# In the first tile, the second tile's attention four steps further back, with the loads in that order

## The edit

In the first tile alone (`before` is false there) the steps of the attention of the second tile are counted from `g = f - 4`: q is transposed at steps 4 to 6 instead of 0 to 2, `k_times_v(3)` stands at step 5 instead of 1, q times kv at 5 to 7 instead of 1 to 3, the squares, the norm and the scaling of the rows four steps later too. On ScalarE `dense_high` now stands ahead of the attention's evacuations of its step. SyncE issues dense piece 3, k and v, dense piece 4, and then q of the second tile, where it had q first and dense piece 4 last. The transposes of x into the dense layer stay at steps 13 to 15.

```diff
--- before.py
+++ after.py
@@ -294,6 +294,10 @@
         def nxt(i, c):
             return (i, c + 1) if c < 2 else (i + 1, 0)
 
+        def attention_at(before):
+
+            return 0 if before else 4
+
         def over_tiles(engine, tile):
 
 
@@ -370,10 +374,11 @@
             sp.dma_start(rows[N:N + 1, 0:DM].rearrange("o (p n) -> p (o n)", n=META),
                          meta[0:DM // META, 0, :]).then_inc(small_in, 16)
             sp.dma_start(rows[N:N + 1, DM:DM + META], padmeta[:, :]).then_inc(small_in, 16)
-            load_q(0, 1)
             load_dense(3)
             load_kv(3, 1, 1)
-            for f in range(4, FC):
+            load_dense(4)
+            load_q(0, 1)
+            for f in range(5, FC):
                 load_dense(f)
 
             def tile(i, c, before=True, ahead=True, kv=False):
@@ -686,18 +691,19 @@
                         y_evacuate(t - 1, m)
                 for f in range(FC):
                     step(i, c, f)
-                    if ahead and f == 0:
-                        qT_evacuate(a, 0)
-                    if not before and f == 1:
-                        kv_evacuate(3, 1, 1)
+                    g = f - attention_at(before)
                     if not before and f + 2 < FC:
                         dense_high(f + 2)
-                    if ahead and f in (1, 2):
-                        o_evacuate(a, f - 1)
-                        qT_evacuate(a, f)
-                    if ahead and f == 3:
+                    if ahead and g == 0:
+                        qT_evacuate(a, 0)
+                    if not before and g == 1:
+                        kv_evacuate(3, 1, 1)
+                    if ahead and g in (1, 2):
+                        o_evacuate(a, g - 1)
+                        qT_evacuate(a, g)
+                    if ahead and g == 3:
                         o_evacuate(a, 2)
-                    if ahead and f == 5:
+                    if ahead and g == 5:
                         root(a)
                     if kv and f in (7, 11):
                         half = (f - 7) // 4
@@ -992,16 +998,17 @@
 
                 for f in range(FC):
                     step(i, c, f)
-                    if ahead and f in (1, 2, 3):
-                        squares(a, f - 1)
+                    g = f - attention_at(before)
+                    if ahead and g in (1, 2, 3):
+                        squares(a, g - 1)
                     if before and f in (1, 3, 5):
                         yT_copy(t - 1, (f - 1) // 2)
                     if before and f in (2, 4, 6):
                         parts_copy(t - 1, (f - 2) // 2)
-                    if ahead and f == 5:
+                    if ahead and g == 5:
                         normalise(a)
-                    if ahead and f in (6, 7, 8):
-                        scale_rows(a, f - 6)
+                    if ahead and g in (6, 7, 8):
+                        scale_rows(a, g - 6)
                     if before and f == 7:
                         lg_copy(t - 1)
                         pick(t - 1)
@@ -1376,12 +1383,13 @@
                 halves = 4 * i + (4, 4, 6)[c]
 
                 def side(s):
-                    if ahead and s in (0, 1, 2):
-                        q_transpose(ia, ca, s)
-                    if not before and s == 1:
+                    g = s - attention_at(before)
+                    if ahead and g in (0, 1, 2):
+                        q_transpose(ia, ca, g)
+                    if not before and g == 1:
                         k_times_v(3)
-                    if ahead and s in (1, 2, 3):
-                        q_times_kv(ia, ca, s - 1, halves)
+                    if ahead and g in (1, 2, 3):
+                        q_times_kv(ia, ca, g - 1, halves)
                     if before and s in (3, 5, 7):
                         if s == 3 and ahead:
                             pe.wait_ge(qT_set, 3 * a + 3)
```

## The computation

```python
# q, k, v: (8, 8, 576, 64); 4608 rows of 512; w_in 512 x 2048, w_out 2048 x 512; all float32
def _attn_ref(q, k, v, g_norm):
    kv = np.einsum('bhsd,bhse->bhde', k, v)
    out = np.einsum('bhsd,bhde->bhse', q, kv)
    rms = np.sqrt(np.mean(out * out, axis=-1, keepdims=True) + 1e-06)
    return (out / rms * g_norm).astype(np.float32)

def _moe_ref(x, w_in, w_out, alpha):
    h = x @ w_in
    g = np.maximum(h, 0.0) + alpha * np.minimum(h, 0.0)
    return (g @ w_out).astype(np.float32)
...
# then _moe2_ref: argmax of 8 gate logits for each row, relu(x @ w1[e]) @ w2[e], scaled
```

## Baseline

| what | value |
|---|---|
| median of 3 runs (lowest to highest) | 1506.88 us (1506.14 to 1508.6) |
| the profiled execution: its own time, its span | 1503.35 us, 1501.5 us |
| TensorE matmul busy, whole span | 1471.3 us (98%) |
| VectorE, ScalarE busy, whole span | 723.3 us (48%), 490.8 us (33%) |
| granted TensorE clock, mean of the span | 0.991 |
| stretch 50 to 60 us: TensorE, VectorE, ScalarE busy | 10.00, 5.18, 3.18 us |
| stretch 80 to 90 us: TensorE, VectorE, ScalarE busy | 10.00, 8.90, 4.39 us |
| start of `hidden` of two later steps of the first tile (L1327) | 61.94 and 66.13 us |
| start of VectorE's first instruction (L979) of two such steps | 82.18 and 86.18 us |
| DMA issued by SyncE: q of the second tile (L332) | from 25.01 us, 3.11 us long |
| ... dense piece 3 (L342), k and v for `k_times_v(3)` (L316) | 31.40 us; 32.36 and 32.84 us |
| ... dense pieces 4 and 5 (L342) | 37.36 and 50.57 us |
| dense piece 4, its high part on ScalarE (L644) | 45.33 us |
| a DMA for 256 KB of `w_in`, issue to landing, median | 2.7 us |

### Its profile

The page is one execution under the profiler, slowest core; times in us unless marked ns, Lnnn a source line. Parts: engine busy times, 40 slices in busy tenths (PEclk is TensorE's granted clock), DMA queues, the critical chain, the costliest instruction groups (busy, mean ns, idle before and its releaser), DMA issues.

```text
span 1501.5 us, 27268 instructions
## 1 busy us (share of the span) xinstructions
PE 1471.3 (98%) x8553; PEld 1280.6 (85%) x8554; DVE 723.3 (48%) x1796; ACT 490.8 (33%) x994; POOL 127.3 (8%) x143
## 2 busy tenths in 40 slices
PE   6899999999999999999999999999999999999997
PEld 6788988888898889898989898887888888888886
DVE  3585555565556565555555555654133114444411
ACT  3343232323232323232232321334233234444422
POOL 1000000000000000000000000112111111111111
PEclk8899999999999999999999999999999999999999
DMA  9242121102121101313000000534133114444411
GB/s 218 82 120 74 33 75 33 43 2 74 33 75 33 43 2 36 70 35 73 23 22 17 6 6 18 118 116 155 44 92 101 46 38 149 154 142 154 149 47 32
DMA packets 100516, 104.51 MB, mean 70 GB/s; under 512 B 55296, under 2 KB 75920, under 8 KB 100434
## 3 DMA queue, kind: packets, MB, share of 16 engines
q1 hardware_dynamic: 91618, 80.99, 19.6%
q0 software_dynamic: 7872, 21.09, 4.4%
q10 hardware_dynamic: 944, 1.33, 0.4%
HBM read 84.04 MB, written 20.65 MB: 70 GB/s over the span
## 4 chain that ended last, share of the span: by engine, by line
PE 91%; DMA 4%; DVE 2%; ACT 1%; issue 1%; POOL 0%; SPq 0%; ACTq 0%; POOLq 0%; DVEq 0%
PE psAcc L1339 25%; PE psH L1327 24%; PE psH L1440 15%; PE psAcc L1461 14%; PE psO L1450 2%; PE psO L1272 2%; PE psO L1242 1%; DMA AR<-in_v_dram 1%; PE psQ L1421 1%; DMA lists<-meta,slot 1%; PE psQ L1258 1%; PE psY L1290 1%; PE psY L1282 1%; DMA AR<-rows,uid 1%; PE psY L1299 1%
## 5 line engine op out<-in xcount | busy, mean ns | idle before, releaser
L1339 PE MATMUL psAcc<-W,XG 128*128 128x512 f32 x1728 | 440.1, 400 | 0.0
L1327 PE MATMUL psH<-XG,W 128*128 128x384 f32 x2304 | 436.3, 337 | 0.7 <-DVE XG L863 0.7
L1327 PEld LDWEIGHTS psH<-XG,W 128*128 128x128 f32 x2304 | 408.6, 188 | 15.5 <-DVE XG L863 0.8
L1339 PEld LDWEIGHTS psAcc<-W,XG 128*128 128x128 f32 x1728 | 314.7, 189 | 66.5 <-issue 5.9
L678 ACT ACTIVATE XG<-AR 128x128 fp32r<-128x128 f32 (+1 forms) x384 | 132.1, 365 | 641.7 <-DVE AR L982 639.5
L979 DVE TENSOR_SCALAR AR<-psH,acol 128x384 f32<-128x384 f32 x192 | 118.4, 617 | 297.3 <-PE psH L1327 297.2
L1440 PE MATMUL psH<-W,XG 128*128 (+1 forms) x996 | 252.0, 402 | 0.0
L1461 PE MATMUL psAcc<-W,XG 128*128 (+1 forms) x984 | 241.8, 394 | 0.0
L1440 PEld LDWEIGHTS psH<-W,XG 128*128 128x128 f32 x996 | 181.7, 189 | 37.3 <-DVE W L960 0.4
L1461 PEld LDWEIGHTS psAcc<-W,XG 128*128 128x128 f32 x984 | 181.7, 188 | 36.8
L1146 DVE TENSOR_TENSOR XG<-psO,XG 128x512 fp32r<-128x512 f32 x82 | 56.6, 690 | 217.8 <-ACT XG L736 217.8
(11 more groups left out here) (200 smaller groups left out, 877.6 us busy)
## 6 DMA issues: line engine op xcount, KB each, us to landing
AR<-in_moe_w_dram SPq DMA_DIRECT2D x68, 512.0 KB, 4.8
AR<-in_k_dram SPq DMA_DIRECT2D x16, 576.0 KB, 5.5
rows<-AR SPq DMA_DIRECT2D x36, 256.0 KB, 2.1
AR<-in_q_dram SPq DMA_DIRECT2D x32, 256.0 KB, 3.1
AR<-in_v_dram SPq DMA_DIRECT2D x14, 576.0 KB, 6.9
AR<-in_moe_w_in_dram SPq DMA_DIRECT2D x16, 256.0 KB, 2.7
AR<-in_moe_w_out_dram SPq DMA_DIRECT2D x16, 256.0 KB, 3.0
AR<-in_v_dram ACTq DMA_DIRECT2D x2, 576.0 KB, 9.5
```

The source lines that it names most:

```text
L1327: mm = pe.matmul(psH[f % 2][:, 0:TILE], w_in_v[:, wp, cc, f * P:(f + 1) * P], xT[:, b, xp, cc, :], start=(cc == 0 and (wp, xp) == PARTS[0] ...
L1339: mm = pe.matmul(psAcc[m][:, :], gT[:, f % 2, gp, m * P:(m + 1) * P], w_out_v[:, wp, f, :], start=(f == 0 and (gp, wp) == PARTS[0]), stop= ...
```

## Expected

TensorE was taken to bound the whole kernel: 6.9 us idle plus 3.5 us of slow clock make 10.4 us, less about 1.2 us, so 1506.9 - 9.2 = 1497.7 us, range 1495.2 to 1501.5 us.

## On the chip

New time over old: 0.9968, so close to no change.

| what | before | after |
|---|---|---|
| median (runs, lowest to highest) | 1505.89 us (20, 1500.96 to 1509.79) | 1501.11 us (20, 1497.61 to 1506.02) |
| ratio after / before, 95% interval | | 0.9968 [0.9959, 0.9978] |
| the profiled execution: its time, its span | 1503.35, 1501.5 us | 1500.92, 1499.1 us |
| granted clock, mean of the span | 0.991 | 0.994 |
| first tile, first hidden group to that of the second tile | 30.23 to 116.28: 86.05 us | 30.34 to 111.71: 81.37 us |

The kernel is 4.8 us faster, about half of the 9.2 forecast. The two traces put the gain in the first tile: it is 4.7 us shorter. From the start of the second tile to the last hidden matmul both traces have the same length (116.28 to 966.6, and 111.71 to 962.1: 850.3 and 850.4 us).

What follows compares the result with a forecast made beforehand.

Steps and rivals of the forecast that it cites:

- the 9.2 forecast: Gain forecast for the whole kernel: 10.4 us won in the first tile less about 1.2 us taken back.
- the wait for v and the slow clock would go: First tile, TensorE at k_times_v(3): 6.9 us idle and 3.5 us of slow clock behind it would be won.
- all 10.4 us lay on the path: First tile: idle time and slow clock, 10.4 us together, all lie on the path that sets the end.
- small waits would take back about 1.2 us of the 10.4: Steps 1 to 4, paced by weight pieces, and VectorE's later transposes of x at step 13: about 1.2 us lost.
- the part the prediction had named: Step 13: VectorE enters the transposes of x later than before, having done the norm at step 9; small waits there.
- The prediction's strongest counter: Steps 3 to 5: late weight pieces 4 and 5, TensorE waits, clock 0.50, about 1507 us; chance of within 0.2% 0.04.
- the gain of the first tile reaches the end: Later tiles start earlier by the same amount and are bound by TensorE, so the 9.2 us should reach the end.

## Review

### Why the prediction was right in its direction and wrong in its size

The kernel before stood still in the first tile: TensorE waited 6.13 us for a load of k and v and 0.75 us for an evacuation, and ran the next groups at half the clock, 10.4 us in all. The change moves the attention that waits four steps back, and the measured gain is 4.8 us (1505.89 to 1501.11 us, ratio 0.9968 [0.9959, 0.9978]). The main cause of the gain is that other work now stands ahead of that late load, so that TensorE works while it arrives: with the attention moved and the loads left in their old order the kernel took 1499.57 us, ratio 0.9966 [0.9951, 0.9981]. The gain is half of what was forecast because the first tile gives 5.7 of the 10.4 us back (10.4 less the 4.7 us by which it got shorter, 86.05 to 81.37).

There is luck in how near the forecast time came. Its range ended at 1501.5 us, 5.4 us under the 1506.9 that it started from, so it asked for a gain of at least 5.4 us, and the gain was 4.8. The measured 1501.11 us lies below that end only because the kernel before, measured in 20 runs, is 1505.89 us and not 1506.88.

- That the wait for v and the slow clock would go: right. The trace after has no wait for that load and a granted clock of 1.00 from 20 us on, and k times v takes 1.62 us where it took 2.83, q times kv 1.13 where it took 2.05. The Trainium skill, "TensorE: Matmul & The Clock Gate", section "HAM oscillation — how this bites in real kernels", tells of such a loss: a wait for a load between groups of matmuls lets the engine fall to its slow clock, so that the next group pays again. The trace before agrees: after 6.13 us of idle time the clock was 0.50, which is 1.2 of 2.4 GHz.
- That all 10.4 us lay on the path: a half truth. With the load of k and v taken out of the kernel before, the first tile got 6.4 us shorter (86.05 to 79.61). The rest stayed: q times kv waited 2.26 us, in place of 0.75, for ScalarE's evacuation of k times v, and the clock fell all the same. Behind the late load stood a chain through ScalarE that the wait had hidden in part. The same chain came along to the new place, where it costs 1.65 us in the trace after. With k times v put one step ahead of its reader (and the weight pieces loaded ahead of k and v) that wait was zero and the first tile 78.08 us.
- That small waits would take back about 1.2 us of the 10.4: this is the step that failed, the mis-sized term of the sum; it measured 5.7 us. Of these, 1.40 are waits for the split of weight pieces 4 and 5 (0.94 and 0.46), 0.97 a q transpose that waits for ScalarE, 1.65 q times kv that waits for ScalarE, 0.77 more at the transpose of x (1.34 against 0.57, the part the prediction had named); the remaining 0.9 us are mostly groups that start anew behind a wait: TensorE was busy for 75.9 us of the first tile, against 75.1 in the kernel before less its 3.5 us of slow clock.
- The prediction's strongest counter, weight pieces 4 and 5 late behind k and v and behind q, with a clock that falls again, was given little chance. It happened, but short of the slow clock: ScalarE waited 1.44 and 1.18 us for the two pieces. The prediction had looked at when the loads are issued, not at how much the queue carries: from 36 to 48 us the loads ran at 231 to 236 GB/s without a pause. A piece is issued only when the piece two before it is split, for piece 4 5.6 us before ScalarE wants it (36.85 and 42.46 us), and k and v, 1.18 MB, take about 5 us at the 235 GB/s of those windows, by an estimate from these two numbers. The piece that is issued behind k and v was late in every order tried: piece 4 (1.44 us), piece 5 when piece 4 went first (1.98 us), piece 6 when 4 and 5 went first (4.02 us, and the first tile 2.0 us longer than after; in its last 2 us the DMA share was 0.07, about one of 16 engines, so that not all of the 4.02 us comes from the bytes ahead). Piece 5 of the kernel after came late in another way: issuing q kept SyncE busy from 37.83 to 43.51 us, though piece 3 was split at 40.82; with the loads in their old order it was issued at 42.00 us, and ScalarE didn't wait for it. The load half of the change also moved q out of a stretch in which the queue had nothing else to do (6 GB/s between 28 and 32 us) into the full one; the attention's move alone, with q loaded early, left a first tile of 80.07 us against 81.37, one trace each; the times don't tell the two apart (ratios 0.9966 and 0.9968). The Trainium skill, "DMA: Bandwidth & Descriptors", section "Issuing engines are not separate DMA queues", says that loads issued from another engine would run on the same 16 DMA engines; no run here tried it.
- The prediction left ScalarE's program order out of its account, and that was a second mistake. A late piece holds ScalarE, and what stands behind it in its program waits with it. In the trace after, the evacuation of a q transpose that TensorE began at 48.69 us ran at 54.38, behind the high parts of two weight pieces. With the evacuations of steps 4 and 5 put ahead of the weight pieces the wait of 0.97 us was gone, though q times kv still waited 1.87 us. VectorE came later to the transposes of x, as forecast (a wait of 1.34 us in place of 0.57).
- That the gain of the first tile reaches the end: right, within the measurement. The second tile starts 4.6 us earlier and the kernel is 4.8 us faster; in the six other variants it started between 2.9 and 8.2 us earlier than before and the kernels were, by their ratios, 3.2 to 7.1 us faster, each start within the interval of its kernel's time. In one trace it did not reach the end whole: with the load of k and v taken out, 3.5 of the 5.2 us by which the second tile started earlier were gone by the start of the last stage, behind waits of 1.39 and 2.37 us.

What stays open: how the 5.7 us divide between the loads and ScalarE's chain, as a late piece makes ScalarE late and the waits behind it grow; and how far the first tile varies between executions. With nothing changed ahead of it, the wait for weight piece 4 was 1.44 us in one trace and 2.08 us in another. The order with q early, pieces 3 and 4, k and v, with k times v a step ahead of its reader, was not tried.

### What to carry to other kernels

A long wait on the critical engine hides shorter ones behind it: before counting it as won, take it away on paper and ask what each later instruction would then wait for, first of all the evacuations on engines that work in program order. When work is moved across a stretch of prefetching, count the bytes of that stretch and not only the moment of issue; here a big transfer among small, just-in-time ones made the next of them late in each of the three places where it was put. And put a producer and its reader a step apart, with the evacuation between them clear of instructions that wait for loads.

### What the hardware showed that was not expected

The clock fell after a wait as short as 2.26 us: with the late load of k and v left out, the granted clock was 0.65 from 40 to 42 us and 0.50 from 42 to 44, behind a product of small matmuls and that wait. Yet in the trace after it held at 1.00 through waits of 0.97 and 1.65 us that lay 3 us apart. In the start-up the same 24 filler transposes took 2.84 us in the trace before and 4.50 us with that load left out (0.50 from 24 to 26 us, after 1.98 us of idle time), which moved the first hidden group by 1.2 us between executions of nearly the same program. The length of the last wait alone doesn't decide it: with 1.79 us, in the kernel with piece 4 ahead of k and v, they took 2.84 us, and with 1.45 us, in the one with the loads in their old order, 4.51.

When the loads piled up, their end was uneven: with three weight pieces ahead of k and v the DMA engines moved 236 GB/s from 50 to 52 us and 18 GB/s from 52 to 54, with a DMA share of 0.07, while TensorE waited for what was still missing.

In the last stage TensorE waits for three gathers; in the eight traces these waits sum to 3.3 to 5.7 us, without order by variant. That alone can set two single executions 2.4 us apart, half of the effect measured here, so one span of each kernel couldn't have shown its size.
